# The low tail product of a split-precision matmul on 64 rows of the array, the gate's beside the value's

**Profile.** How to read it: one execution, slowest core, us unless ns; L and a number is a source line. 1 busy time by engine, 2 the same in 40 slices (tenths; PEclk the granted TensorE clock), 3 DMA queues, 4 the chain that set the end, 5 groups by cost and what they waited for, 6 DMA issues and landing times.

```text
span 1400.6 us, 20078 instructions
## 1 busy us (share of the span) xinstructions
PE 1351.4 (96%) x7104; PEld 1182.2 (84%) x7104; DVE 998.3 (71%) x1372; ACT 514.3 (37%) x925; POOL 57.9 (4%) x45
## 2 busy tenths in 40 slices
PE   0988999999999999999999999999999999999998
PEld 0877788888888888888888888888888888888887
DVE  8879976766776766776766776766776766776753
ACT  3344333333333333433333333333333333333332
POOL 7311100000000000000000000000000000000000
PEclk9999999999999999999999999999999999999999
DMA  9000100110100110110110110110110110110000
GB/s 285 32 37 29 40 27 24 40 39 29 39 33 18 39 39 28 39 38 12 39 39 28 39 39 11 39 39 28 39 39 11 39 39 28 39 39 11 11 12 12
DMA packets 13534, 52.21 MB, mean 37 GB/s; under 512 B 1488, under 2 KB 5072, under 8 KB 13392
## 3 DMA queue, kind: packets, MB, share of 16 engines
q1 hardware_dynamic: 13520, 52.04, 11.0%
HBM read 39.45 MB, written 12.58 MB: 37 GB/s over the span
## 4 chain that ended last, share of the span: by engine, by line
PE 93%; DVE 5%; issue 1%; DMA 0%; POOL 0%; ACT 0%; SPq 0%; DVEq 0%; POOLq 0%
PE ps L391 20%; PE ps L369 13%; PE ps L377 12%; PE ps L370 12%; PE ps L373 12%; PE ps L378 12%; PE ps L393 9%; DVE attn L534 2%; DVE hid_lo L558 1%; PE ps L342 1%; DVE prod L529 1%; PE ps L346 0%; DVE hid L596 0%; DMA slab<-in_x 0%; DVE stat L578 0%
## 5 line engine op out<-in xcount | busy, mean ns | idle before, releaser
L596 DVE TENSOR_TENSOR hid<-ps,silu 128x512 f32<-128x512 f32 x384 | 265.2, 691 | 353.5 <-PE ps L378 348.7
L461 ACT ACTIVATE silu<-ps 128x512 f32<-128x512 f32 x384 | 229.7, 598 | 744.7 <-PE ps L378 740.1
L391 PE MATMUL ps<-down_w,hid_hi 128*128 128x384 f32 x1536 | 455.5, 354 | 4.4 <-DVE hid_lo L558 4.2
L393 PE MATMUL ps<-down_w,hid_lo 128*128 128x192 f32 x1536 | 385.5, 251 | 0.0
L369 PE MATMUL ps<-xt_hi,up_hi 128*128 128x512 f32 x768 | 312.7, 407 | 0.6 <-ACT xt_hi L193 0.3
L391 PEld LDWEIGHTS ps<-down_w,hid_hi 128*128 128x128 f32 x1536 | 288.9, 188 | 20.9 <-DVE hid_lo L558 5.9
L393 PEld LDWEIGHTS ps<-down_w,hid_lo 128*128 128x128 f32 x1536 | 292.8, 191 | 14.7
L377 PE MATMUL ps<-xt_tail,tail_hi 128*128 128x512 f32 x768 | 304.0, 396 | 0.1
L370 PE MATMUL ps<-xt_hi,up_lo 128*128 128x512 f32 x768 | 303.1, 395 | 0.0
L373 PE MATMUL ps<-xt_lo,up_hi 128*128 128x512 f32 x768 | 302.7, 394 | 0.3 <-DVE xt_lo L547 0.3
L378 PE MATMUL ps<-xt_tail,tail_lo 128*128 128x512 f32 x768 | 300.1, 391 | 0.0
(11 more groups left out here) (40 smaller groups left out, 347.2 us busy)
## 6 DMA issues: line engine op xcount, KB each, us to landing
slab<-in_x SPq DMA_DIRECT2D x30, 960.0 KB
out<-out_sb SPq DMA_DIRECT2D x32, 384.0 KB, 2.3
probs<-in_weight_gen SPq DMA_DIRECT2D x1, 3136.0 KB, 15.1
slab<-in_x SPq DMA_DIRECT2D x2, 840.0 KB
down_raw<-in_moe_w_out SPq DMA_DIRECT2D x1, 1152.0 KB, 9.9
up_raw<-in_moe_w_gate SPq DMA_DIRECT2D x4, 192.0 KB, 8.8
tail_raw<-in_moe_w_gate SPq DMA_DIRECT2D x8, 96.0 KB, 8.7
up_raw<-in_moe_w_val SPq DMA_DIRECT2D x4, 192.0 KB, 8.5
```

What stands on the lines that cost most here:

```text
L391: nc.tensor.matmul(down_ps[:, t, 0:2 * D], hid_hi[j % RING][:, rows], w, start=j == 0, stop=False)
L393: last = nc.tensor.matmul(down_ps[:, t, 0:D], hid_lo[j % RING][:, rows], w[:, 0:D], start=False, stop=j == MT - 1)
L461: nc.scalar.activation(silu[j % 2][:], gate_ps[bank(par, j)], ACT.Silu).then_inc(silu_done, 1)
L596: nc.vector.tensor_tensor(hid[j % RING][:], value_ps[bank(par, j)], silu[j % 2][:], ALU.mult).then_inc(hid_done, 1)
```

**Old kernel.**

- median of 3 runs: 1401.66 us (1400.05 to 1402.56)
- span of the profiled execution: 1400.6 us
- TensorE matmul (PE) busy: 1351.4 us, 96% of the span, 7104 instructions
- TensorE weight load (PEld) busy: 1182.2 us, 84%
- VectorE (DVE) busy: 998.3 us, 71%
- ScalarE (ACT) busy: 514.3 us, 37%
- chain that ended last: PE 93%, DVE 5%, issue 1%
- granted TensorE clock, 700 to 741.6 us: 1.00 of full speed

**Computes.**

```python
w = np.exp(weight_gen - np.max(weight_gen, axis=-1, keepdims=True))
w = w / (np.sum(w, axis=-1, keepdims=True) + 1e-09)
x_unf = x_pad[:, idx, :].reshape(B, S, K, H, group)      # B, S, D = 4, 4096, 192; H, K = 8, 7
x = np.einsum('bshk,bskhg->bshg', w, x_unf).reshape(B * S, D)
g = x @ w_gate                                           # 192 x 1536
val = x @ w_val                                          # 192 x 1536
out = (g * (1.0 / (1.0 + np.exp(-g))) * val) @ w_out     # 1536 x 192
```

**Change tried.** The last of the five matmuls of gate and of value (`tail_lo` times `xt_tail`) contracts over 64 rows in place of 128: over the high part of the tail alone, so the product of low part with low part is left out. The gate's uses rows 0 to 63 of the array; the value's uses rows 64 to 127, for which ScalarE writes the tail's high part a second time, onto partitions 64 to 127 of the new tile `xt_twin`, once in a group. The two stand one behind the other at the end of the slot's ten, so that the gate's bank is finished at the same point as the value's. One tile `tail_lo` holds the gate's low weights on its upper half and the value's on its lower; GpSimd computes only these halves.

```diff
@@ split_xt_hi (ScalarE)
             last.then_inc(xt_hi_done, 1)
+            act.wait_ge(xt_hi_done, 2 * g + 2)
+            nc.scalar.copy(xt_twin[par][TAIL:P, :], xt_tail[par][0:TAIL, :]).then_inc(xt_twin_done, 1)
@@ GpSimd
-            for raw, hi, lo in weight_pieces():
+            for n, (raw, hi, lo) in enumerate(weight_pieces()):
                 done += 1
                 pool.wait_ge(weights_hi, done)
+                if n != 4 and (n - (n > 4)) % 2 == 1:
+                    half = slice(0, TAIL) if (n - (n > 4)) % 4 == 1 else slice(TAIL, P)
+                    raw, hi, lo = raw[half], hi[half], lo[half]
                 nc.gpsimd.tensor_tensor(lo, raw, hi, ALU.subtract).then_inc(weights_lo, 1)
@@ up (TensorE)
-                for i, (dst, ready, taken) in enumerate(((gate_ps[b], gate_ready, silu_done),
-                                                         (value_ps[b], value_ready, hid_done))):
+                dst = (gate_ps[b], value_ps[b])
+                for i, taken in enumerate((silu_done, hid_done)):
...
-                    nc.tensor.matmul(dst, tail_hi[i][:, cols], xt_tail[par][:], start=False, stop=False)
-                    nc.tensor.matmul(dst, tail_lo[i][:, cols], xt_tail[par][:], start=False,
-                                     stop=True).then_inc(ready, 1)
+                    nc.tensor.matmul(dst[i], tail_hi[i][:, cols], xt_tail[par][:], start=False, stop=False)
+                if j == 0:
+                    pe.wait_ge(xt_twin_done, n + 1)
+                nc.tensor.matmul(dst[0], tail_lo[0:TAIL, cols], xt_tail[par][0:TAIL, :], start=False,
+                                 stop=True).then_inc(gate_ready, 1)
+                nc.tensor.matmul(dst[1], tail_lo[TAIL:P, cols], xt_twin[par][TAIL:P, :], start=False,
+                                 stop=True).then_inc(value_ready, 1)
```

More of the change, by code:

```diff
@@ L110, in build @@
         tail_hi = [sb(f"tail_hi{i}", [P, F], F32R) for i in range(2)]
-        tail_lo = [sb(f"tail_lo{i}", [P, F], F32R) for i in range(2)]
+        tail_lo = sb("tail_lo", [P, F], F32R)
         down_w = sb("down_w", [P, MT, 2 * D], F32R)
@@ L126, in build @@
         xt_tail = [sb(f"xt_tail{i}", [P, GCOLS], F32R) for i in range(2)]
+        xt_twin = [sb(f"xt_twin{i}", [P, GCOLS], F32R) for i in range(2)]
         silu = [sb(f"silu{i}", [P, GCOLS]) for i in range(2)]
@@ L155, in build @@
         xt_split = sem("xt_split")
+        xt_twin_done = sem("xt_twin_done")
         gate_ready = sem("gate_ready")
@@ L184, in weight_pieces @@
                     yield up_raw[i][:, cols], up_hi[i][:, cols], up_lo[i][:, cols]
-                    yield tail_raw[i][:, cols], tail_hi[i][:, cols], tail_lo[i][:, cols]
+                    yield tail_raw[i][:, cols], tail_hi[i][:, cols], tail_lo[:, cols]
                 if c == 0:
@@ L368, in up @@
                         pe.wait_ge(taken, q - 1)
-                    nc.tensor.matmul(dst, up_hi[i][:, cols], xt_hi[par][:], start=True, stop=False)
-                    nc.tensor.matmul(dst, up_lo[i][:, cols], xt_hi[par][:], start=False, stop=False)
+                    nc.tensor.matmul(dst[i], up_hi[i][:, cols], xt_hi[par][:], start=True, stop=False)
+                    nc.tensor.matmul(dst[i], up_lo[i][:, cols], xt_hi[par][:], start=False, stop=False)
                     if j == 0 and i == 0 and first:
                         pe.wait_ge(xt_split, 1)
-                    nc.tensor.matmul(dst, up_hi[i][:, cols], xt_lo[par][:], start=False, stop=False)
+                    nc.tensor.matmul(dst[i], up_hi[i][:, cols], xt_lo[par][:], start=False, stop=False)
                     if j == 0 and i == 0:
                         pe.wait_ge(xt_split, 2 * n + 2)
-                    nc.tensor.matmul(dst, tail_hi[i][:, cols], xt_tail[par][:], start=False, stop=False)
-                    nc.tensor.matmul(dst, tail_lo[i][:, cols], xt_tail[par][:], start=False,
-                                     stop=True).then_inc(ready, 1)
+                    nc.tensor.matmul(dst[i], tail_hi[i][:, cols], xt_tail[par][:], start=False, stop=False)
[5 more added lines that the diff above has]
+                                 stop=True).then_inc(value_ready, 1)
             def down(n, j, first=False):
```

**Outcome.** Run time went up by 4.1%.

The changed kernel took 1459.84 us (median of 4 runs, 1459.52 to 1460.86) against 1402.11 us for the kernel before, a ratio of 1.0409 with a 95% interval of 1.0389 to 1.0429: 57.7 us slower, and above the predicted range. That is 57.7 / 384 = 0.15 us for each slot. The granted clock is the same, 1.00 in the middle of both spans.

The account below looks back on a forecast made before the run. TensorE was taken to set the pace; 384 slots x 0.21 us saved by side-by-side products took 81 us off, with nothing back for row switches or elsewhere. Forecast 1325 us, range 1308 to 1440 us.

Parts of the forecast that it names:

- the price of the switches of rows: On TensorE, between 128 and 64 rows: put at nothing, since the mapping to halves may be tracked by rows without draining.
- The sum of the prediction: Over 384 slots on TensorE: 0.21 us saved in each, 81 us in all, nothing given back elsewhere; 1325 us forecast.
- a drain of half the size: At each change of rows on TensorE, half the assumed loss of overlap; claimed to leave about 1363 us.
- The path to the slower side: Array empties at both row changes: 0.32 us against 0.23 saved per slot, 1436 us, more if load exposed; slower 0.36.
- The saving: Each slot's two low tail products run side by side: 0.23 us less 0.02 for the second's start, 81 us.
- The rest of the sum: ScalarE's extra copy, once in each of 32 groups, falls in idle time; later gate results still leave a slot: no cost.

**Why the prediction was wrong.**

**The main cause.** Each switch of TensorE between 128-row and 64-row matmuls (a change of rows) costs 0.19 us, and the changed kernel has two of them in each of the 384 slots to save one matmul of 0.23 us, the distance from one 512-column matmul's start to the next. With the two 64-row products moved apart, so that a slot goes to 64 rows and back twice and nothing runs side by side, the kernel took 1692.95 us against 1404.79 us: 288 us over 768 such excursions is 0.375 us for each, 0.19 us a switch. The changed kernel gives the same figure: 57.7 us lost plus 384 x 0.23 = 88 us saved is 146 us, 0.38 us a slot. Net, a slot loses 0.38 - 0.23 = 0.15 us, and 384 x 0.15 = 58 us is the measured loss.

**What a switch is made of.** While TensorE stays at 128 rows, the load for the next matmul starts together with the matmul before it, and that next matmul follows at 0.23 us. At the border, in the changed kernel's trace, the load starts 0.31 us after the last 128-row matmul (704.04 against 703.73 us), and 0.10 us more go by until its own matmul streams: its record lasts 0.49 us in place of 0.39. That is 0.41 us in place of 0.23, 0.18 us more. On the way back it is the same: the load starts 0.42 us after the pair's load (704.47 against 704.05 us), which is 0.32 us after the pair began to stream, and 0.10 us follow. The ends of matmuls in the record are modelled, but the starts bear the 0.10 us out: the first matmul of `down` behind the pair is followed by the next after 704.75 - 704.47 = 0.28 us, where the kernel before has 706.72 - 706.55 = 0.17 us. When the pair stood twice in a slot, the second pair's loads were hidden and it cost 0.236 us, so it is the border that is paid for and not the 64-row form.

**The step that failed: the price of the switches of rows.** The sum of the prediction took 384 x 0.21 = 81 us off for two products side by side and put nothing back for the switches, on the ground that the mapping to halves of the array may be tracked by rows, so that nothing drains; no row of the trace before spoke for that. It was an assumption in the one place that decided the sign, and it was wrong by 384 x 0.38 = 146 us. Two smaller figures of the prediction don't follow from its own terms: 81 us off 1401.66 us is 1321 us and not the forecast 1325, and a drain of half the size, 0.16 us against 0.23 us saved, gives 1375 us and not 1363. Neither bears on the outcome.

**The path to the slower side was the right one, priced a little too low.** The prediction's rival had the array run empty at each switch, with 0.16 us of overlap showing twice in a slot, which gave 1436 us, and it named the exposed weight load without putting a time on it. Most of what was measured is that 0.16 us: by the records the pair streams from 704.14 us (0.10 us after its start), while the 128-row matmul before it ends at 704.12 us (as modelled), so that nothing of the two overlaps. The two switches cost 0.38 us and not 0.32, and 384 x 0.06 = 23 us is what lies between 1436 and 1459.84 us. That these 0.06 us are the load is not shown: the load does start late, but its 0.18 us lie partly under the matmul before it. The Trainium skill, TensorEngine Tiling (Array Packing), Key Properties, says that a change of tiling mode drains the engine; the traces here fit that, with no overlap left at the border where there was 0.16 us.

**The saving was right.** The prediction let the two 64-row products run side by side and took 0.02 us off each saving for the start of the second. They do run side by side: their records start 0.01 us apart, and with the value's product left out the kernel took 1461.86 us, no less than with it (1459.84 us). A second pair in each slot added 0.236 us, so a pair has the pace of one matmul, 0.23 us. The Trainium skill, TensorE: Matmul & The Clock Gate, Part 3: Packing small matmuls, states that matmuls on different row groups run concurrently; this trace agrees, with the starts 0.01 us apart.

**The rest of the sum was right as well.** The new copy and the later gate results cost nothing: TensorE's waits on other engines were 37.4 and 3.9 us, where the kernel before has 38.8 and 4.2, and none of them names the copy or the banks of gate and value; the new order with 128-row products, without the copy, took 1402.35 us, a ratio of 0.9988 (0.9973 to 1.0002) to the kernel before.

**What stays open.** Whether the load at the border is held back because the array has to be empty, or because weights for other rows can't be loaded ahead, was not told apart; the runs show the price of both together, 0.19 us a switch.

**What to carry to other kernels.**

Packing two 64-row matmuls side by side saves one matmul's pace, here 0.23 us, but entering and leaving the 64-row form cost 0.38 us where 128-row matmuls stood before and behind. By an estimate from these numbers, for 512 columns, it pays only if at least two pairs stand together between switches, and then saves 2 x 0.23 - 0.38 = 0.08 us for two pairs. Two pairs together were run, at 1550.45 us, but only as added work and not in place of four 128-row matmuls. In a stream of matmuls whose weight loads are hidden, look at each place where the number of rows changes and count the places before counting the matmuls saved. When the sign of a forecast hangs on one price that no row shows, give the case with the price paid at least the same weight as the case without it.

**What the runs showed of the hardware.**

- Beside a 64-row matmul, a second one on the other 64 rows is free (1459.84 us with it, 1461.86 us without, at ratios of 1.0409 and 1.0407). A pair that follows another pair costs 0.236 us, the pace of one 128-row matmul of 512 columns (0.23 us).
- From 64 rows to 64 rows the weight loads stay hidden even on the same rows: the second pair's loads started 0.10 us behind those of the first pair, under its matmuls (704.83 against 704.73 us).
- The price of a switch of rows was the same in both directions within 0.01 us (0.31 and 0.32 us to the load, 0.10 us from the load to the stream). It was also the same whether a 384-column matmul of `down` or a 512-column one of `up` stood behind it: the load came 0.42 and 0.43 us after the record of the 64-row matmul had started.
